# Gate stages placed behind the transposes of the probabilities

### Which function is being tuned?

```python
scores = np.where(mask, SCALE * q @ k.T + bias, -1e9)      # causal, window 128
x = (softmax(scores) @ v)                                  # 2304 tokens x 512
h = x @ w_in                                               # 512 -> 2048
y = (np.maximum(h, 0) + alpha * np.minimum(h, 0)) @ w_out  # 2048 -> 512
logits = y @ w_gate                                        # 512 -> 8: the gate
# tokens to experts in the order of the logits, 288 to each; then
out[mask_e] = np.maximum(y[mask_e] @ w1[e], 0) @ w2[e]
```

### What was edited?

The plan no longer takes a gate stage ahead of "up". It adds the half steps of attention that are due behind "up", looks for the last "turn_p" among them, and puts the gate stage directly behind that. If there is none the stage stays queued for a later step; in the last chunk, which has no attention left, it goes directly behind "up". Bank and semaphore of a stage go by the step that it lands in, so `gate_turn`, by which "up" finds out which stage used its bank in the step before, now looks into the plan.

```diff
@@ mlp_plan
             split_weights(next_w + 2)
-            if gating:
-                plan.append((*gating.pop(0), (m + 1) % 2, m))
             plan.append(("up", m))
+            after = len(plan)
             attend(min(end, goal(2)))
+            turned = [i for i in range(after, len(plan)) if plan[i][0] == "turn_p"]
+            if gating and (turned or c == NCHUNK - 1):
+                plan.insert(turned[-1] + 1 if turned else after, (*gating.pop(0), (m + 1) % 2, m))
@@ build
+        gate_at = {item[3]: (int(item[0] == "gate"), item[1]) for item in first if item[0] in ("turn_y", "gate")}
+
         def gate_turn(m):
-            c, j = divmod(m - F1T - 2, F1T)
-            return (j % 2, c * CT + j // 2) if 0 <= c < NCHUNK - 1 and j < 2 * CT else None
+            return gate_at.get(m)
```

### Where does the old version spend its time?

How to read it: one execution, slowest core, us unless ns; L and a number is a source line. 1 busy time by engine, 2 the same in 40 slices (tenths; PEclk the granted TensorE clock), 3 DMA queues, 4 the chain that set the end, 5 groups by cost and what they waited for, 6 DMA issues and landing times.

```text
span 916.0 us, 18575 instructions
## 1 busy us (share of the span) xinstructions
PE 850.5 (93%) x6801; PEld 770.5 (84%) x6801; DVE 501.2 (55%) x1733; ACT 413.9 (45%) x1178; POOL 433.5 (47%) x442
## 2 busy tenths in 40 slices
PE   3788999999999999999999999967989999999995
PEld 2677888889898989888898998954978888999994
DVE  4856657666566566666665642346776766311111
ACT  5866555455444444554544422113343434555531
POOL 5588433323333233333233222204858687899741
PEclk9999999999999999999999999976999999999998
DMA  6344111111110101111110001005435454555501
GB/s 197 120 143 140 36 58 35 35 42 35 41 36 18 58 19 35 59 36 36 41 36 24 1 2 40 1 24 186 161 124 181 126 177 141 182 191 201 164 27 34
DMA packets 35497, 74.31 MB, mean 81 GB/s; under 512 B 4816, under 2 KB 5072, under 8 KB 35408
## 3 DMA queue, kind: packets, MB, share of 16 engines
q1 hardware_dynamic: 31088, 62.76, 21.1%
q0 software_dynamic: 3072, 9.44, 3.2%
q10 hardware_dynamic: 1248, 0.93, 0.3%
HBM read 63.68 MB, written 9.44 MB: 80 GB/s over the span
## 4 chain that ended last, share of the span: by engine, by line
PE 80%; DVE 11%; issue 2%; ACT 2%; POOL 2%; DMA 1%; ACTq 0%; SPq 0%; DVEq 0%; POOLq 0%
PE bank L591 20%; PE bank L578 20%; PE bank L706 10%; PE bank L723 9%; PE bank L557 6%; PE bank L546 4%; PE bank L533 3%; PE bank L630 3%; DVE reach L972 2%; PE bank L606 1%; PE bank L687 1%; DVE hot L1020 1%; DVE prob L898 1%; DMA w_raw<-moe_w_out 1%; DVE prob L886 1%
## 5 line engine op out<-in xcount | busy, mean ns | idle before, releaser
L1084 POOL TENSOR_TENSOR h_lo<-hid,h_hi 128x256 fp32r<-128x256 f32 x144 | 106.3, 738 | 317.0 <-ACT h_hi L781 316.9
L781 ACT ACTIVATE h_hi<-hid 128x256 fp32r<-128x256 f32 x144 | 60.0, 417 | 262.5 <-PE bank L591 251.9
L1056 POOL TENSOR_TENSOR w_lo<-ew_stage,w_hi 128x512 fp32r<-128x512 f32 x126 | 158.5, 1287 | 23.1 <-ACT w_hi L818 22.6
L919 DVE TENSOR_SCALAR hid<-bank,alpha 128x256 f32<-128x256 f32 x144 | 69.4, 482 | 148.1 <-PE bank L578 145.9
L591 PE MATMUL bank<-wo_hi,h_hi 128*128 128x512 f32 x288 | 114.2, 397 | 0.0
L591 PE MATMUL bank<-wo_hi,h_lo 128*128 128x512 f32 x288 | 113.5, 394 | 0.0
L591 PE MATMUL bank<-wo_lo,h_hi 128*128 128x512 f32 x288 | 112.7, 391 | 0.0
L578 PE MATMUL bank<-x_hi,wi_hi 128*128 128x256 f32 x576 | 94.7, 287 | 0.0
L578 PE MATMUL bank<-x_hi,wi_lo 128*128 128x256 f32 x576 | 92.7, 283 | 0.0
L578 PE MATMUL bank<-x_lo,wi_hi 128*128 128x256 f32 x576 | 92.7, 283 | 0.0
L578 PEld LDWEIGHTS bank<-x_hi,wi_hi 128*128 128x128 f32 x576 | 84.9, 190 | 7.9
(11 more groups left out here) (146 smaller groups left out, 1945.5 us busy)
## 6 DMA issues: line engine op xcount, KB each, us to landing
ew_stage<-moe_w SPq DMA_DIRECT2D x64, 512.0 KB, 3.7
raw<-qkv SPq DMA_DIRECT2D x40, 384.0 KB, 3.0
y_rows<-w_raw SPq DMA_DIRECT2D x18, 256.0 KB, 2.0
w_raw<-moe_w_in SPq DMA_DIRECT2D x16, 256.0 KB, 3.3
w_raw<-moe_w_out SPq DMA_DIRECT2D x16, 256.0 KB, 2.8
bias<-c_bias ACTq DMA_DIRECT2D x1, 768.0 KB, 6.2
xg<-y_rows,tok_idx POOLq DMA_INDIRECT x24
result<-o_row,tok_idx POOLq DMA_INDIRECT x24, 4.0
```

Of the source, the lines that this page charges most:

```text
L781: s.activation(h_hi[:, n % 2, :], hid[:, n % 2, :], ACT.Copy).then_inc(h_hi_done, 1)
L919: step(v.tensor_scalar(hid[:, k, :], h, 0.0, alpha[:, f:f + 1], ALU.min, ALU.mult))
L1056: eng.tensor_sub(half_of(w1_lo, w2_lo, n, h), ew_stage[:, n % NSTAGE, h * D:(h + 1) * D], half_of(w1_hi, w2_hi, n, h)).then_inc(signal, 1)
L1084: g.tensor_sub(h_lo[:, n % 2, :], hid[:, n % 2, :], h_hi[:, n % 2, :]).then_inc(h_lo_done, 1)
```

### How fast was the old version?

| | |
|---|---|
| time, median of 3 runs | 920.79 us (918.49 to 921.63) |
| the profiled execution's own time | 918.47 us |
| its span | 916.0 us |
| granted clock of TensorE, mean | 0.976 |
| busy: PE, PEld | 850.5 us (93%), 770.5 us (84%) |
| busy: DVE, ACT, POOL | 501.2 (55%), 413.9 (45%), 433.5 us (47%) |
| chain that ended last | PE 80%, DVE 11% |
| of it, L591 ("down") and L578 ("up") | 20% each |
| of it, L546 ("turn_p") | 4% |

### What did the forecast say?

The prediction took TensorE to bound the kernel where the change acts. Savings of 2.3 us idle time and 2.5 us change of kind, less 0.4 us in the last chunk, made 4.4 us: 916.4 us, 8 in 10 between 912.8 and 920.6 us.

### Did it help?

Run time went up by 0.78%.

The changed kernel takes 927.31 us (median of 4 runs, 925.03 to 928.88); the kernel before, beside it, 920.52 us. The ratio is 1.0078, 95% interval 1.0045 to 1.0111: slower by 0.8%, where 916.4 us was forecast.

What follows compares the result with a forecast made beforehand.

Steps and rivals of the forecast that it cites:

- TensorE bounds the kernel where the change acts: TensorE has 80% of the chain's span, so its savings move the end; other engines' shifts cost nothing unless TensorE waits.
- few microseconds: Between 130 and 690 us, TensorE's waits on other engines, claimed to be small and mostly in the routing behind the MLP.
- one first product later: At the stages' new place, hid is long done, so 2.3 of 2.7 us of idle time falls away.
- idle time ahead of the stages: Ahead of the first product, stages waited 2.7 us for issue and hid; 2.3 us counted as saved.
- a change of kind: Behind the transposes of chunks 1 to 7, 0.09 us per stage is paid already; 28 stages save 2.5 us.
- 0.4 us in the last chunk: Four stages without such transposes, between a second and a first product, charged 0.09 us each.
- ScalarE's copies of the turned rows: Ahead of the probabilities' copy, 16 copies of about 0.65 us could add 10.3 us, giving 926.7 us; held unlikely.

### Why was the prediction wrong?

The main cause (a chunk is 256 tokens, with 16 MLP steps; a step has a first product, and the second product of two steps earlier): in steps 2 to 5 of each chunk the gate stages stood where TensorE would otherwise have waited for VectorE, and there they were partly free. With all stages taken out, the seven chunks 1 to 7 took 426.52 us; with the stages ahead of the first product in steps 2 to 5 they took 437.76 us, with the changed placement 444.61 us. The same 28 stages thus cost 11.2 us before and 18.1 us after. The 6.9 us between are the loss.

- The prediction held that TensorE bounds the kernel where the change acts, so that what TensorE saves moves the end. This is the step that failed: it allowed that TensorE might start to wait for another engine, weighed that for ScalarE alone and put VectorE's part at nothing. TensorE's waits there were small (0.6 us on the low parts of the probabilities and of x) because the stages filled them. (The "few microseconds" of waits that it read between 130 and 690 us are some 20 us in that list, nearly all behind the MLP; up to 600 us they are 1.6 us.) It also took a stage to come one first product later; in the plan five of the seven chunks have their first stage only at step 5. In steps 2 to 5 the first half of an attention step and its second half fall into neighbouring MLP steps. Between them VectorE runs PReLU, max, norm and low parts for 3.6 us, while TensorE has a second and a first product, 2.8 us. A gate product of 0.8 us in between closed the gap: in step 5 of chunk 4 it is 3.9 us from the second product to the transposes of the probabilities with it and without it. Without it TensorE waits up to 0.9 us ahead of the transposes, and up to 0.4 us ahead of the values: 7.1 us in all, 5.6 us of it on this chain of VectorE and 1.5 us, in chunks 1 and 5, on low parts that themselves waited for a copy by ScalarE. A wait listed with 0.90 us costs a little more, 323.55 - (322.01 + 0.48) = 1.06 us, since the ends of matmuls are modelled.
- Shown by three runs. With the stages in their old place ahead of the first product, only at steps 7 to 10, the kernel took 926.11 us and had the same waits (7.3 us). With the stages removed the same waits were there (7.3 us). With 14 dummy products of 0.9 us put into steps 3 and 5 of the changed kernel, 12.6 us of work added only 7.0 us to the time, 5.8 us in the steps where they stood, and the waits fell to 1.5 us. That the waits end on VectorE's chain was shown by leaving out one of the two multiplications of the norm: the chain became 0.29 us shorter, and in chunks 2, 4, 6 and 7 the waits at steps 3 and 5 became 0.25 to 0.28 us shorter. The Trainium skill (Perfetto Trace Analysis, in the section Optimization Strategies of its part on DMA performance) says that where the matmul engine idles for others, the engines that block it are to be made faster. The trace agrees: those waits shrank by 0.25 us and more for 0.29 us taken from VectorE.
- It counted 2.3 us of idle time ahead of the stages as saved. That idle time did fall away: none is listed ahead of a stage after the change. But in the steps that VectorE's chain sets, an idle microsecond ahead of a stage is only another place for the same wait (argued from where the stages stood; no run took that idle time away alone).
- It counted 0.09 us for each of 28 stages, 2.5 us, for a change of kind on TensorE that the transposes have paid already. Mis-sized. The first product does start 0.08 us faster (0.56 to 0.48 us for its first four matmuls), but most of it comes back between transposes and gate. Step 7 of chunk 4 before, without a stage behind them, and after, with a gate product behind them:

```profile
330.35 0.60 PE L546 MATMUL bank<-ident,prob 128*128 128x128 f32 x4
330.70 0.36 PE L557 MATMUL bank<-pT_hi,kv_hi 128*128 128x256 f32 x1
```

```profile
331.93 0.60 PE L549 MATMUL bank<-ident,prob 128*128 128x128 f32 x4
332.37 0.96 PE L609 MATMUL bank<-w_gate,w_raw 128*128 128x8 f32 x8
333.18 0.37 PE L560 MATMUL bank<-pT_hi,kv_hi 128*128 128x256 f32 x1
```

  The four transposes take 0.35 us up to the values and 0.44 us up to a gate product, which takes its 0.81 us as ever. Where nothing covers them, the 28 stages cost 18.6 us ahead of the first product at steps 7 to 10 and 18.1 us behind the transposes: 0.5 us of gain by these traces, not 2.5 us.
- It charged 0.4 us in the last chunk. That chunk won 0.3 us (42.50 to 42.16 us from its step 1 to the last first product); its first turned rows had waited 0.17 us for the copy of y before, and after the change they do not wait.
- As the strongest way to a slower kernel it named ScalarE's copies of the turned rows, ahead of the copy of the probabilities. The result is on that side, and the 926.7 us that it gave for this case is near the measured 927.31 us by chance: the kernel with the stages at steps 7 to 10, ahead of the first product, lost as much, and the waits of chunk 4 come ahead of that chunk's first stage. After the change no matmul up to 600 us is listed as waiting for a copy by ScalarE, and one weight load waited 0.4 us for a turned row's copy. The row that priced these copies shows another copy, of y; the turned rows' own took 0.60 us each.

### What carries over to other kernels?

Work on the bounding engine is cheap where it stands in a time that another engine's chain sets, and a profile shows no wait there as long as the work fills it. Before moving such work, take it out in thought (or in a run) and compare the chains that meet at the next wait: here 3.6 us on VectorE against 2.8 us on TensorE. Then ask of the new place not only what it saves but whether anything is waiting there to be covered.

### What did the runs show of the hardware?

Two float32 kinds of work behind one another were not free on TensorE: at step 7 of chunk 4, four 128x128 transposes took 0.44 us up to a float32 product of 8 columns, against 0.35 us up to an fp32r product. The 0.09 us is as much as the first four matmuls of an fp32r product lost behind a float32 stage (0.56 against 0.47 us).

TensorE's granted clock fell while the profile shows the engine busy. In the profiled run of the changed kernel with the shortened norm (span, busy time of each engine, then the granted clock, DMA share, GB/s):

```profile
385.00:390.00 5.00, 5.00 (x45) 4.53 (x44) 2.10 (x9) 1.58 (x6) 0.73 (x1) 1.00 0.01 3
390.00:392.00 2.00, 2.00 (x9) 1.68 (x8) 0.77 (x5) 0.00 (x0) 0.00 (x0) 0.62 0.00 0
392.00:394.00 2.00, 2.00 (x9) 1.81 (x9) 0.46 (x2) 1.14 (x5) 0.68 (x1) 0.52 0.00 0
394.00:396.00 2.00, 2.00 (x20) 1.80 (x18) 1.41 (x7) 1.74 (x7) 1.68 (x3) 1.00 0.00 0
```

TensorE was busy for all 5.00 us ahead of the fall, and yet the granted clock went to 0.62 and 0.52, close to the lower of its two levels (1.2 of 2.4 GHz). The second product in that stretch took 2.39 us instead of 1.44 us and the next first product 2.11 us instead of 1.52 us, 1.5 us in all. Directly ahead of the fall stood short work: transposes of 64 rows, a gate product of 8 columns, scores and values of 128 columns. The profiled run with the dummies had the same fall behind the same work of chunk 5: a granted clock of 0.50 from 400 to 403 us, with TensorE busy throughout; the changed kernel's profiled run, with that work too, kept 1.00 there. So the work alone does not decide it, and the cause stays open. The Trainium skill (TensorE: Matmul & The Clock Gate, What's actually happening) gives idling as what lowers the clock; these two traces show a fall with no idle time listed directly ahead of it.
